# Weight copies on ScalarE moved around the start of the first Winograd expert

### What is the reference?

```python
def _moe_ref(x, domain_probs, w1, w2):      # x: 1152x512, w1: 4x512x1024, w2: 4x1024x512
    p = domain_probs / (domain_probs.sum(-1, keepdims=True) + 1e-09)
    for e in range(E):
        h = np.maximum(x @ w1[e], 0.0)
        out += p[:, e:e + 1] * (h @ w2[e])
```

### What was edited?

Two places in ScalarE's list. In the last block of expert 0 (`UNITS - 1`), the copies of the first w1 pair of expert 1 come right after the eviction of chunk 4 instead of after that of chunk 5 and its T copies. In the first iteration of expert 1, the `hi` copies of w2 chunks 2 to 7 no longer stand in the middle of pairs 1, 2 and 3, two at a time, but at the end of pairs 0, 1 and 2. Those of chunks 0 and 1 stay in pair 0.

```diff
             for f in range(FC):
                 high(UNITS - 1, f)
+                if f == 4:
+                    high_pair(1, 0)
                 for g, d, half in T_STEPS[f]:
                     for t in ("T4",) if half else ("T1", "T3", "T2"):
                         if (g, t) != (1, "T1"):
                             high_t(T_MADE.index((g, d, t)))
-                if f == 5:
-                    high_pair(1, 0)
...
-                    if k == START[1]:
-                        for c in (2 * p, 2 * p + 1):
+                    if k == START[1] and p == 0:
+                        for c in (0, 1):
                             high_w2(1, c)
...
                     high_quarter(k, p, "C21")
                     high_quarter(k, p, "C12")
+                    if k == START[1] and p < 3:
+                        for c in (2 * p + 2, 2 * p + 3):
+                            high_w2(e, c)
```

### Where does the old version spend its time?

How to read it: one execution, slowest core, us unless ns; L and a number is a source line. 1 busy time by engine, 2 the same in 40 slices (tenths; PEclk the granted TensorE clock), 3 DMA queues, 4 the chain that set the end, 5 groups by cost and what they waited for, 6 DMA issues and landing times.

```text
span 647.6 us, 10568 instructions
## 1 busy us (share of the span) xinstructions
PE 637.5 (98%) x3904; PEld 568.5 (88%) x3904; DVE 404.6 (62%) x799; ACT 332.8 (51%) x831; POOL 278.0 (43%) x277
## 2 busy tenths in 40 slices
PE   7999999999999999999999999999999999999998
PEld 6888888899888989898889889889899988899996
DVE  7655544775764556334456234438988888889896
ACT  6987564243431343211343211336887787877774
POOL 5794222127761587300686100335722577732221
PEclk9999999999999999999999999999999999999999
DMA  8824100002220122100032000111440000001011
GB/s 312 276 66 137 65 14 1 1 2 91 71 81 17 33 96 100 33 1 1 33 107 91 33 0 1 37 62 50 152 157 0 2 2 0 2 2 49 1 49 50
DMA packets 19612, 36.88 MB, mean 57 GB/s; under 512 B 3240, under 2 KB 4264, under 8 KB 19560
## 3 DMA queue, kind: packets, MB, share of 16 engines
q1 hardware_dynamic: 19560, 36.20, 16.4%
HBM read 33.84 MB, written 2.36 MB: 56 GB/s over the span
## 4 chain that ended last, share of the span: by engine, by line
PE 93%; ACT 4%; DVE 1%; issue 1%; DMA 0%; DVEq 0%; ACTq 0%
PE ps_o L683 38%; PE ps_h L599 23%; PE ps_h L657 14%; PE ps_q L657 6%; PE ps_a L683 5%; PE ps_b L683 3%; ACT scratch L802 2%; PE ps_a L535 1%; PE ps_o L569 1%; ACT scratch L812 1%; PE ps_b L569 0%; PE ps_a L547 0%; DMA scratch<-in_qk_dil 0%; PE ps_q L547 0%; PE ps_b L719 0%
## 5 line engine op out<-in xcount | busy, mean ns | idle before, releaser
L683 PE MATMUL ps_o<-w_hi,h_hi 128*128 128x512 f32 x360 | 142.9, 397 | 0.1
L683 PE MATMUL ps_o<-w_lo,h_hi 128*128 128x512 f32 x360 | 142.2, 395 | 0.0
L683 PE MATMUL ps_o<-w_hi,h_lo 128*128 128x512 f32 x357 | 141.6, 397 | 0.0
L1447 POOL TENSOR_TENSOR w_lo<-raw,w_hi 128x512 fp32r<-128x512 f32 x32 | 41.5, 1319 | 157.1 <-ACT w_hi L856 157.1
L599 PE MATMUL ps_h<-x_hi,w_hi 128*128 128x384 f32 (+1 forms) x320 | 104.5, 327 | 0.0
L599 PE MATMUL ps_h<-x_lo,w_hi 128*128 128x384 f32 (+1 forms) x320 | 102.4, 320 | 0.0
L599 PE MATMUL ps_h<-x_hi,w_lo 128*128 128x384 f32 (+1 forms) x320 | 102.2, 319 | 0.0
L1461 POOL TENSOR_TENSOR h_lo<-rational,h_hi 128x384 fp32r<-128x384 f32 x47 | 47.7, 1015 | 108.7 <-ACT h_hi L1037 108.7
L683 PEld LDWEIGHTS ps_o<-w_hi,h_lo 128*128 128x128 f32 x357 | 67.0, 188 | 16.0
L683 PEld LDWEIGHTS ps_o<-w_lo,h_hi 128*128 128x128 f32 x360 | 67.6, 188 | 11.3
L683 PEld LDWEIGHTS ps_o<-w_hi,h_hi 128*128 128x128 f32 x360 | 67.7, 188 | 11.2 <-issue 0.4
(11 more groups left out here) (156 smaller groups left out, 1434.7 us busy)
## 6 DMA issues: line engine op xcount, KB each, us to landing
raw<-in_weights SPq DMA_DIRECT2D x24, 512.0 KB, 3.6
raw<-in_weights SPq DMA_DIRECT2D x32, 256.0 KB, 2.6
raw_last<-in_weights SPq DMA_DIRECT2D x16, 256.0 KB, 6.1
scratch<-in_qk_dil SPq DMA_DIRECT2D x8, 352.0 KB, 5.1
scratch<-in_qk_plain SPq DMA_DIRECT2D x8, 304.0 KB, 4.3
out_t<-acc SPq DMA_DIRECT2D x9, 256.0 KB, 2.1
scratch<-in_v_dil SPq DMA_DIRECT2D x8, 208.0 KB
scratch<-in_v_plain SPq DMA_DIRECT2D x8, 192.0 KB, 4.0
```

The costliest lines, as they stand in the source:

```text
L683: last = nc.tensor.matmul(sum_bank(k, t), h[:, cols], w[:, f, :], start=f == 0 and i == 0, stop=f == FC - 1 and i == 2)
L1447: last = nc.gpsimd.tensor_tensor(w1_lo[:, 2 * p + c].rearrange("p a b -> p (a b)"), raw1[:, c], w1_hi[:, 2 * p + c].rearrange("p a b -> p ...
```

### How fast was the old version?

| | |
|---|---|
| median of 3 runs | 649.4 us (649.35 to 649.41) |
| the profiled execution | 649.41 us |
| its span | 647.6 us |
| busy: PE, DVE, ACT, POOL | 637.5, 404.6, 332.8, 278.0 us |
| share of PE in the chain that ended last | 93% |
| granted clock of TensorE | 1.0 (full) throughout |

### What was predicted before the run?

The prediction took TensorE to bound the kernel: 2.9 us of new wait before A12 B21, less most of an old 0.86 us wait, gave 1.8 us; 649.4 + 1.8 = 651.2 us, range 650.2 to 652.3.

### Faster or slower?

Run time went up by 0.73%.

The kernel with the change takes 654.4 us in the median of four timed runs (652.88 to 654.71), against 649.4 us (649.35 to 649.45) before on the same chip: 5.0 us more. The ratio, which lies near that of the means (654.1 against 649.4 us), is 1.0073, with a 95% interval of 1.0055 to 1.009, so the change makes the kernel slower.

What follows compares the result with a forecast made beforehand.

Steps and rivals of the forecast that it cites:

- the late snapshot: Before A12 B21 of the second pair: snapshot behind w2 copies ends near 163.9 instead of 160.0, costing 1.8 us net.
- worth nothing: First w1 pair's copies, about 1.9 us, fit ScalarE's idle 2.60 us ahead of 137.91; nothing they gate is waited for.
- the old 0.86 us: TensorE's wait for VectorE's sum ahead of the product at 163.03; most of it would be won back.
- a tie, perhaps some tenths more: Third pair: copies, subtractions and loads end near 177.1, its product due near 177.3; perhaps some tenths of a us lost.
- The fourth: Pairs after the third: longer than the chain of copies, subtractions and loads, so no further loss was put down.
- The rival of the prediction: Not slower: loads land well before 2.6 us, copies through by 161.1, 649.2 us; faster 5%, within 0.2% 15%.

### Why was the prediction wrong?

The direction and the main path were right: 651.2 us was forecast, 654.4 us measured, and the range ended at 652.3 us. The main cause of the 5.0 us is the late snapshot, which was forecast; together with the fall of the clock behind it, it cost 3.18 us when it was tried alone. The step that failed is the one that called the early copies of the first w1 pair "worth nothing": they cost 1.76 us, which with the snapshot's 2.0 us alone makes 653.1 us and leaves the range. The clock, some 1.2 us, stood nowhere in the sum. Each of the three parts was isolated.

**The late snapshot (main cause, forecast, 2.0 us).** The change puts ScalarE's w2 copies ahead of the snapshot. The prediction said that the w2 copies for chunks 2 and 3, put at the end of the first pair, would wait for loads that leave only as GpSimd frees the buffer, and would hold up the snapshot that the product A12 B21 needs: 2.9 us of new wait, less "most of" the old 0.86 us, 1.8 us in all. (The 1.8 us follow from its start times, 164.9 less 163.03 us; 2.9 less 0.86 would be 2.0.) The kernel after has A12 B21 waiting 2.67 us, behind a snapshot at 165.54 whose last copy waited for a load until 165.00. With the w2 copies alone moved, the run at full clock took 651.69 us, 1.97 us more than the 649.72 us of the kernel before on that chip; with the same copies placed right behind the snapshot, 649.72 us, nothing. The third pair, forecast as "a tie, perhaps some tenths more", lost some 0.3 us: its A12 B21 went from 175.44 to 179.54, 4.10 us, and its next product from 176.32 to 180.52, 4.20 us, where the pair began 3.94 us late. The fourth, of which nothing was expected, lost 0.15 us more in this profile (next product from 189.46 to 193.81, 4.35 us).

**The clock behind that wait (not forecast, 1.2 us in most runs).** The prediction's sum took a wait of TensorE at its length and put nothing down for what follows it. In three of four runs of the kernel after the mean granted clock was 0.997, and these took 654.38 to 654.71 us, against 652.88 us in the timed run at 1.0 (the profiled run, also at 1.0, took 653.76 us; 0.29 us of that it had lost ahead of everything that was changed, and what else sets these two apart stays open). With the w2 copies alone it was the same: 652.86 to 653.09 us at 0.997, 651.69 us at 1.0. In the profile with the w2 copies alone moved, at 0.997, TensorE is idle for 2.38 us, starts again at the higher level, 2.4 GHz, and a little over 1 us later falls near 1.2 GHz: the 3 us from 166 on show a granted clock of 0.55, and matmuls of 512 columns come every 0.43 instead of every 0.23 us. The product behind the delayed one and the outer products that follow it (S3 T3 to the start of A22 T4) take 6.02 us there, against 4.48 us in the kernel after at full clock, 1.5 us more. Of this 0.3 us come back, since TensorE, later by then, no longer waits in the third pair; the runs show 1.2 us. With the wait filled by 16 idle matmuls the clock stayed at 1.0 in four runs of four, although the delay grew to 3.49 us, and the loss was 2.62 us, all of it delay; the full change with the same filling showed no run at 0.997 either. So the fall comes with the idleness and not with the delay. The Trainium skill, "TensorE: Matmul & The Clock Gate" (Part 1), states that the throttled state is the default and that activity lifts it. The filled runs agree: kept busy, TensorE kept its clock. A wait of 2.67 us in the profiled run of the kernel after did not bring it down, so it does not follow each such wait.

**The first w1 pair's copies (step that failed, 1.76 us).** The prediction called this move "worth nothing", since the copies fit into an idle 2.60 us of ScalarE. They do fit: with GpSimd's part held back until VectorE's transforms were through, they ran just as early and the kernel took 649.71 us, as long as before (649.72 us). The step did say that "GpSimd can do its part earlier", and looked only for who waits for that part. What it left out is what GpSimd's earlier work does to VectorE. GpSimd's subtractions, at 141.60 before, start at 136.19, beside VectorE's transforms, which are at that time the busiest work next to TensorE's (15.59 us busy of the 16 from 120 on). VectorE's additions of two SBUF operands grow from 0.42 to 2.07 us, next to a GpSimd subtraction of 2.03 us; ScalarE's T copies slip from 137.91 to 141.92, the eviction of chunk 5 behind them from 138.69 to 142.70, and TensorE waits 1.50 us at 143.82 for VectorE's `lo` part of that chunk. With this move alone the kernel took 651.48 us, 1.76 us more. The Trainium skill, "SBUF — State Buffer" (SBUF: two separate sides), states the mechanism: VectorE and GpSimd share a pair of ports that one holds for a whole instruction, and a VectorE instruction with two SBUF inputs needs it against a GpSimd one that reads SBUF. The trace agrees: the instruction beside the 2.03 us one took 2.07 us and ended 0.29 us behind it, while one with a PSUM operand kept its 0.56 us. The kernel before showed the sign already: a VectorE instruction that reads `stage` and `h_hi`, both in SBUF, took 2.09 us while GpSimd's subtraction ran from 155.41 to 157.25. The prediction did not ask what that means for an earlier GpSimd.

```profile
155.51 2.09 DVE L1226 SCALAR_TENSOR_TENSOR h_lo<-stage,h_hi 128x320 fp32r<-128x320 f32 x1 [1.67 <-ACT h_hi L901]
...
155.41 1.84 POOL L1453 TENSOR_TENSOR s_lo<-s_stage,s_hi 128x768 fp32r<-128x768 f32 x1
```

The sum: 1.76 us for the pair and 3.18 us for the w2 copies (2.0 at full clock, 1.2 for the clock) are 4.9 us, against the 5.0 us measured for the change.

The rival of the prediction, that the loads land long before 2.6 us and the wait vanishes, did not come: the second load was issued near 162.3 us (the two issues take from 160.87 to 162.72, one of them 0.38 us) and its copy started at 165.00, 2.7 us later.

### What carries over to other kernels?

Ahead of an instruction that the busiest engine waits for, an in-order list must hold nothing that waits for a load; the same copies one place later cost nothing. When work is moved early into a gap, follow what it releases: an engine that starts sooner may collide with one that ran undisturbed until then. A new wait on TensorE is to be priced with a possible fall of its clock behind it, here 1.2 us behind a wait of 2.4 us.

### What did the runs show of the hardware?

- VectorE beside GpSimd, both reading two operands in SBUF: 0.42 us became up to 2.07 us beside an instruction of 2.03 us, and ended 0.29 us after it. It looks as if it waited for the other's end instead of sharing with it. Beside other GpSimd instructions the growth was less (two additions took 1.85 instead of 0.75 us).
- The granted clock fell after an idle time of 2.38 us, not at once: the matmuls up to 165.00 came at full pace, those from about 165.5 did not, and it was back at 1.0 from 169 on (the w2 copies alone). Of the nine runs with a wait of this kind unfilled (five of the full change, its profiled one among them, four of the w2 copies alone) six show a mean clock of 0.997; of the eight with the wait of 1.50 us alone none, and none of the eight with the wait filled. What decides between the runs with one and the same wait is not known.
- TensorE in fp32 on a 128x128 identity: 16 matmuls are 32 records, and take 3.49 us.
